# Tile 0's swapped x by engine copies, an order of first loads, and the logits in two further pieces

## What was changed

Tile 0's xS is written by three copies of ScalarE and three of VectorE, counted by a semaphore `first_swap`, and no longer by the DMA. The sync engine asks for the first logits and the first x, waits for those logits, and then asks for weight chunk 0, tile 1's x, weight chunk 1 and the remaining logits. The warm-up starts at `att` 9. VectorE makes tile 1's mixing operations 0 to 4 ahead of step 0. The remaining logits go in groups of 6 and 7 tiles, each with its own maximum, shift and exponential, and the exponentials stand behind the high part in their step.

```diff
--- before.py
+++ after.py
@@ -34,7 +34,8 @@
 KS = 3
 SLOT = KS * CW + WOC
 ATT_OPS = 17
-WARM_AT = 10
+WARM_AT = 9
+GROUPS = ((0, 3), (3, 9), (9, TILES))
 WARM_UP = (14, 6)
 TWO_PI = 2.0 * math.pi
 INV_2PI = 1.0 / TWO_PI
@@ -170,6 +171,7 @@
         tx_done = sem("tx_done")
         tx_hi = sem("tx_hi")
         tx_split = sem("tx_split")
+        first_swap = sem("first_swap")
         swap_in = [sem("swap_even_in"), sem("swap_odd_in")]
         gate_up, val_up = sem("gate_up"), sem("val_up")
         sig_done = sem("sig_done")
@@ -240,10 +242,10 @@
                              y1_dram[t]).then_inc(y1_in[parity], 16)
 
             load_x_start(0)
+            sp.wait_ge(logits_in[0], 16)
             load_w1(0)
+            load_x_start(1)
             load_w1(1)
-            swap_halves(0, 0)
-            load_x_start(1)
             sp.dma_start(gen_sb[:, first:], gen_v[:, first:]).then_inc(logits_in[1], 16)
             sp.wait_ge(w1_lo, CH)
             sp.wait_ge(wo1_lo, 2)
@@ -416,7 +418,7 @@
 
                 nc.scalar.activation(warm[:, n:n + 1], seed[:, :], function)
 
-            def step1(t, u, f, last=False, extra=None):
+            def step1(t, u, f, last=False, extra=None, after=None):
                 k = t * F1 + f
                 b = 2 * pair_of(u, f)
                 act.wait_ge(gate_up, k + 1)
@@ -434,14 +436,16 @@
                     output1_hi_b(t - 1)
                 act.wait_ge(prod_done, k + 1)
                 nc.scalar.activation(gh[:, f % RING, :], hid[:, f % RING, :], ACT.Copy).then_inc(hi1, 1)
+                if after:
+                    after()
                 if f == TPOS and not last:
                     transposed_hi(t + 1, 1 - u, 2 * pair_of(u, None))
 
-            def segment1(t, u, extra={}, then={}):
+            def segment1(t, u, extra={}, then={}, after={}, after_then={}):
                 for f in range(LAG1, F1):
-                    step1(t, u, f, extra=extra.get(f))
+                    step1(t, u, f, extra=extra.get(f), after=after.get(f))
                 for f in range(LAG1):
-                    step1(t + 1, 1 - u, f, extra=then.get(f))
+                    step1(t + 1, 1 - u, f, extra=then.get(f), after=after_then.get(f))
 
             def segment1_last(t, u, extra={}):
                 for f in range(LAG1, F1):
@@ -503,6 +507,10 @@
             split_wo1_hi(0)
             bring_table(ACT.Sigmoid, 1)
             transposed_hi(0, 0, 2)
+            act.wait_ge(tx_hi, 4)
+            nc.scalar.activation(xS[DB:, 0, 2, :], xT[0:DB, 0, 2, :], ACT.Copy).then_inc(first_swap, 1)
+            nc.scalar.activation(xS[DB:, 0, 0, :], xT[0:DB, 0, 0, :], ACT.Copy).then_inc(first_swap, 1)
+            nc.scalar.activation(xS[0:DB, 0, 0, :], xT[DB:, 0, 0, :], ACT.Copy).then_inc(first_swap, 1)
             for f in range(CH, 2 * CH):
                 split_w1_hi(f)
             step1(0, 0, 0)
@@ -510,17 +518,17 @@
             step1(0, 0, 1)
             step1(0, 0, 2)
 
-            def exp_of_rest():
-                act.wait_ge(shifted, 2)
-                nc.scalar.activation(tapw[:, EARLY:, :], tapw[:, EARLY:, :],
-                                     ACT.Exp).then_inc(exp_done, 1)
+            def exp_of(group):
+                a, b = (tile * HT for tile in GROUPS[group])
+                act.wait_ge(shifted, group + 1)
+                nc.scalar.activation(tapw[:, a:b, :], tapw[:, a:b, :], ACT.Exp).then_inc(exp_done, 1)
                 bring_table(ACT.Sigmoid, 2)
 
             segment1(0, 0, extra={4: lambda: split_w1_hi(8), 5: lambda: split_w1_hi(9),
                                   6: lambda: split_w1_hi(10), 7: lambda: split_w1_hi(11),
                                   9: lambda: split_wo1_hi(2)},
-                     then={1: exp_of_rest})
-            segment1(1, 1)
+                     after_then={1: lambda: exp_of(1)})
+            segment1(1, 1, after={11: lambda: exp_of(2)})
             with act.Fori(1, PAIRS - 1) as i:
                 segment1(i * 2, 0)
                 segment1(i * 2 + 1, 1)
@@ -625,8 +633,7 @@
 
             mix_two_ahead = {9: (0, 1, 2, 3), 10: (4,), 11: (5, 6)}
             mix_one_ahead = {0: (7,), 1: (8, 9), 2: (10,), 3: (11, 12), 4: (13,), 5: (14,), 6: (15,), 7: (16,)}
-            mix_in_first = {0: (0, 1, 2, 3), 1: (4, 5), 2: (6, 7), 3: (8, 9), 4: (10, 11), 5: (12, 13),
-                            6: (14, 15), 7: (16,)}
+            mix_in_first = {0: (5, 6), 1: (7, 8), 2: (9,), 3: (10, 11), 4: (12,), 5: (13,), 6: (14, 15), 7: (16,)}
 
             def step1(t, u, f, one_ahead=True, two_ahead=True, extra=None):
                 k = t * F1 + f
@@ -718,22 +725,20 @@
             nc.vector.memset(tsum[:, :], 0.0).then_inc(acc_free, 4)
             nc.vector.memset(prob[:, 0, :], 0.0).then_inc(y_stored, 16)
 
-            rest = slice(EARLY, PER_PART * HEADS)
-
-            def maximum(part, s):
-                dve.wait_ge(logits_in[part], 16)
-                nc.vector.tensor_reduce(tmax[:, 0:s.stop - s.start], tapw[:, s, :], AX.X,
-                                        ALU.max).then_inc(max_done, 1)
-
-            def shift(part, s):
-                n = s.stop - s.start
-                dve.wait_ge(max_done, part + 1)
-                nc.vector.tensor_tensor(tapw[:, s, :], tapw[:, s, :],
-                                        tmax[:, 0:n].unsqueeze(2).to_broadcast([P, n, TAPS]),
+            def maximum(group):
+                a, b = (tile * HT for tile in GROUPS[group])
+                dve.wait_ge(logits_in[min(group, 1)], 16)
+                nc.vector.tensor_reduce(tmax[:, 0:b - a], tapw[:, a:b, :], AX.X, ALU.max).then_inc(max_done, 1)
+
+            def shift(group):
+                a, b = (tile * HT for tile in GROUPS[group])
+                dve.wait_ge(max_done, group + 1)
+                nc.vector.tensor_tensor(tapw[:, a:b, :], tapw[:, a:b, :],
+                                        tmax[:, 0:b - a].unsqueeze(2).to_broadcast([P, b - a, TAPS]),
                                         ALU.subtract).then_inc(shifted, 1)
 
-            maximum(0, slice(0, EARLY))
-            shift(0, slice(0, EARLY))
+            maximum(0)
+            shift(0)
             dve.wait_ge(exp_done, 1)
             dve.wait_ge(halo_zero, 4)
             for o in range(3):
@@ -764,11 +769,19 @@
             dve.wait_ge(shared_taps, 3)
             nc.vector.tensor_tensor(mixed[:, :, :], mixed_first, shared[0], ALU.add).then_inc(att, 4)
             transposed_lo(0, 0, 2)
+            dve.wait_ge(tx_split, 4)
+            nc.vector.tensor_copy(xS[DB:, 0, 1, :], xT[0:DB, 0, 1, :]).then_inc(first_swap, 1)
+            nc.vector.tensor_copy(xS[0:DB, 0, 1, :], xT[DB:, 0, 1, :]).then_inc(first_swap, 1)
+            nc.vector.tensor_copy(xS[0:DB, 0, 2, :], xT[DB:, 0, 2, :]).then_inc(first_swap, 1)
+            for o in range(5):
+                mix_op(1, 1, o)
             for f in range(LAG1):
                 step1(0, 0, f)
 
-            segment1(0, 0, extra={10: lambda: maximum(1, rest)}, then={0: lambda: shift(1, rest)})
-            segment1(1, 1, extra={9: lambda: dve.wait_ge(exp_done, 2)})
+            segment1(0, 0, extra={10: lambda: maximum(1)}, then={0: lambda: shift(1)})
+            segment1(1, 1, extra={6: lambda: maximum(2), 9: lambda: dve.wait_ge(exp_done, 2),
+                                  10: lambda: shift(2)})
+            dve.wait_ge(exp_done, 3)
             with dve.Fori(1, PAIRS - 1) as i:
                 segment1(i * 2, 0)
                 segment1(i * 2 + 1, 1)
@@ -888,7 +901,10 @@
                 b = 2 * pair_of(u, f)
                 for n in range(len(gate_passes)):
                     if f == 0 and n == XT_PASSES:
-                        pe.wait_ge(swap_in[u], (t - u) * 16 + 32)
+                        if isinstance(t, int) and t == 0:
+                            pe.wait_ge(first_swap, 6)
+                        else:
+                            pe.wait_ge(swap_in[u], t * 16 + u * 16)
                     if f == TPOS and not last and n == len(gate_passes) - 1:
                         pe.wait_ge(prod_done, k)
                         pe.wait_ge(att, (t + 2) * ATT_OPS)
```

## The program it belongs to

```python
# x (2, 4096, 192), weight_gen (2, 4096, 8, 7)
w = exp(weight_gen - max over taps); w = w / (sum over taps + 1e-9)
out[b, s, h, g] = sum over k of w[b, s, h, k] * x_pad[b, s + k, h, g]   # 6 zeros ahead of each sequence
x = out.reshape(8192, 192)
x = (sigmoid(x @ w_gate) * (x @ w_val)) @ w_out      # 192 -> 1536 -> 192
h = x @ w_in                                         # 192 -> 2048
return (h * cos(h)) @ w_out2                         # 2048 -> 192
```

## Where the time went without the edit

| what | value |
|---|---|
| median of 3 runs | 1256.52 us (1255.97 to 1258.06) |
| profiled execution, its own time | 1258.62 us |
| span of the profile | 1256.3 us |
| TensorE matmuls busy | 1221.3 us (97%) |
| VectorE busy | 894.5 us (71%) |
| ScalarE busy | 749.8 us (60%) |
| GpSimd busy | 371.7 us (30%) |
| one step in the steady part, on the chain | 18 matmuls 2.04 us, 10 matmuls 1.13 us |
| VectorE: tap weights of tile 0 ready, mixed tile 0 ready | at 8.8 us, at 20.1 us |
| first transposes | at 21.7 us |
| maximum and shift of the remaining 13 tiles' logits | 3.17 us and 3.19 us |
| a table load of ScalarE | 1.28 us |
| DMA between 10 and 16 us | 188 GB/s |

### One profiled run, no edit

One profiled execution on the slowest core, in us unless ns is written; L12 is line 12 of the kernel. 1 busy time (PEld: TensorE's weight loads), 2 busy tenths in 40 slices (PEclk: granted clock), 3 DMA queues, 4 the chain that ended last, 5 costly groups with the idle time before them and its releaser, 6 DMA issues.

```text
span 1256.3 us, 24800 instructions
## 1 busy us (share of the span) xinstructions
PE 1221.3 (97%) x9000; PEld 1054.7 (84%) x9000; DVE 894.5 (71%) x1385; ACT 749.8 (60%) x1398; POOL 371.7 (30%) x295
## 2 busy tenths in 40 slices
PE   3889999999999999999999999999999999999998
PEld 2678888888888888888887999999999999999998
DVE  5897888888888888888767565566556555655664
ACT  2454444445444445444567777777777777777776
POOL 4200000000000000000134555555555555555555
PEclk9999999999999999999999999999999999999999
DMA  7515211222111222111401110110101001011100
GB/s 158 146 44 149 82 45 49 69 81 81 56 50 56 81 81 69 38 56 51 127 26 51 38 38 25 38 38 13 38 38 38 25 38 38 13 38 38 38 4 22
DMA packets 18491, 69.18 MB, mean 55 GB/s; under 512 B 1956, under 2 KB 5666, under 8 KB 18336
## 3 DMA queue, kind: packets, MB, share of 16 engines
q1 hardware_dynamic: 18464, 68.81, 17.9%
HBM read 37.34 MB, written 18.87 MB: 45 GB/s over the span
## 4 chain that ended last, share of the span: by engine, by line
PE 92%; DVE 4%; DMA 2%; issue 1%; ACT 1%; SPq 0%; DVEq 0%
PE up L811 29%; PE up L794 23%; PE acc L815 16%; PE acc L859 15%; PE acc L858 7%; DMA xS<-xT 1%; PE acc L855 1%; DVE gl L654 1%; DMA xs<-in_x_dram 1%; DVE hid L638 1%; PE up L867 1%; PE acc L856 0%; PE acc L940 0%; DVE tapw L731 0%; DVE tap_b L550 0%
## 5 line engine op out<-in xcount | busy, mean ns | idle before, releaser
L350 POOL TENSOR_TENSOR gl<-hid,gh 128x512 fp32r<-128x512 f32 x256 | 329.4, 1287 | 257.2 <-ACT gh L467 257.2
L680 DVE SCALAR_TENSOR_TENSOR hid<-up,tapw 128x512 f32<-128x512 f32 x256 | 177.0, 692 | 232.4 <-ACT tapw L456 226.2
L794 PE MATMUL up<-xT,w2h 128*128 128x512 f32 x768 | 259.9, 392 | 0.8 <-DVE hid L687 0.8
L456 ACT ACTIVATE tapw<-up 128x512 int32<-128x512 f32 x256 | 154.2, 603 | 153.5 <-PE up L794 153.4
L811 PE MATMUL up<-xS,w1h 64*128 64x512 f32 x1152 | 237.1, 388 | 2.6 <-DVE mixed L554 2.6
L423 ACT ACTIVATE hid<-up 128x512 f32<-128x512 f32 x192 | 114.9, 599 | 172.7 <-PE up L811 172.6
L436 ACT ACTIVATE gh<-hid 128x512 fp32r<-128x512 f32 x192 | 121.5, 633 | 148.7 <-DVE hid L638 148.6
L794 PE MATMUL up<-xT,w2l 128*128 128x512 f32 x512 | 200.7, 392 | 0.0
L811 PE MATMUL up<-xT,w1h 64*128 64x512 f32 x1152 | 196.2, 391 | 3.7 <-DVE hid L638 2.6
L815 PE MATMUL acc<-gh,wo 64*128 64x512 f32 x1152 | 196.5, 391 | 2.2 <-DVE y_a L597 2.2
L638 DVE TENSOR_TENSOR hid<-hid,up 128x512 f32<-128x512 f32 x192 | 131.3, 684 | 78.0 <-ACT hid L423 76.8
(11 more groups left out here) (83 smaller groups left out, 1840.9 us busy)
## 6 DMA issues: line engine op xcount, KB each, us to landing
xs<-in_x_dram SPq DMA_DIRECT2D x14, 960.0 KB
xS<-xT SPq DMA_DIRECT2D x32, 384.0 KB, 4.9
first_mlp_out<-outs SPq DMA_DIRECT2D x16, 768.0 KB, 3.3
xT<-first_mlp_out SPq DMA_DIRECT2D x16, 768.0 KB, 4.3
out_dram<-outs SPq DMA_DIRECT2D x16, 384.0 KB, 2.3
xs<-in_moe_w_out_dram SPq DMA_DIRECT2D x1, 1536.0 KB, 8.9
tapw<-in_weight_gen_dram SPq DMA_DIRECT2D x1, 1456.0 KB, 11.0
raw<-in_moe_w_gate_dram SPq DMA_DIRECT2D x3, 384.0 KB, 11.1
```

What stands on the lines that cost most here:

```text
L350: nc.gpsimd.tensor_tensor(gl[:, r, :], hid[:, r, :], gh[:, r, :], ALU.subtract).then_inc(lo2, 1)
L456: nc.scalar.activation(turns[:, f % 2, :], up[:, f % 4, :], ACT.Copy, bias=QUARTER).then_inc(turns_done, 1)
L680: nc.vector.scalar_tensor_tensor(hid[:, r, :], up[:, f % 4, :], QUARTER, turns[:, f % 2, :], op0=ALU.add, op1=ALU.subtract).then_inc(frac_ ...
L794: ins = nc.tensor.matmul(dst, w, xT[:, parity, part, :], start=n == 0, stop=n == len(passes) - 1)
```

## Measured

Faster: a run takes 0.77% less time than it did.

| | before | after |
|---|---|---|
| median | 1256.72 us (4 runs) | 1247.34 us (1246.43 to 1247.52, 4 runs) |
| ratio, 95% interval | | 0.9923 [0.9906, 0.994] |
| profiled execution, own time | 1258.62 us | 1247.35 us |
| span | 1256.3 us | 1245.3 us |
| TensorE matmuls busy | 1221.3 us (97%) | 1218.9 us (98%) |

The kernel became 9.4 us faster by the medians. The two spans lie 11.0 us apart, mainly because the profiled execution of before was 1.9 us above its median.

A forecast was written before the change was run, and what follows sets the result against it. TensorE, 97% busy, was taken to bound nearly all of the kernel, with gains in the first 95 us: 4.3 + 3.4 + 1.2 + 4.5 - 1.2 = 12.2 us, so 1244.3 us, range 1240.5 to 1248.5.

The forecast's parts named there:

- The early start: Up to tile 0's first sigmoid: it would start at 28.7 us instead of 32.98, a gain of 4.3 us.
- The first x no longer set the start: At the kernel's start: x, asked for alone, would no longer hold up VectorE's first mixing product, about 1.8 us.
- The warm-up, begun one operation earlier: Ahead of tile 0's transposes: TensorE's warm-up matmuls would cost about 0.9 us less.
- The swap by three copies of ScalarE: Ahead of step 0: copies on ScalarE and VectorE replace the 5.5 us of the DMA, saving some 3.5 us.
- The second weight chunk: Ahead of the first sigmoid: queued some 5 us behind tile 1's x, it would put that sigmoid at 28.7 us.
- Steps 0 to 8: Between these steps' sigmoids: 27.9 us would fall to VectorE's 24.5 with five mixing operations fewer, a gain of 3.4 us.
- The 1 to 1.5 us for the clock: Behind TensorE's idle slice near step 8: the clock's slow recovery would go, counted as 1.2 us in the sum.
- The logits in two pieces: Steps 9 to 16: each piece's exponential and shift is halved, 4.5 us back, less 1.2 us given back in tile 1.
- The slack: Steps 9 to 16: TensorE was taken to have about 3 us to spare at the product.
- the second pair of table loads: In tile 1: the added loads around another exponential would give back 1.2 us.

## Afterwards

### Why the prediction was right, and where its sum was wrong

The time fell inside the range (1247.34 us; 1244.3 was foretold, 1240.5 to 1248.5), and what it named for the first 60 us (a late x, the wait for the swap's DMA, a full VectorE, a low clock behind the idle time) is what the traces show. Several of its sizes there were off and made up for each other, which was luck. The gain was 9.4 us and not 12.2, or 11.0 in the profiled executions, mainly because one step failed: the exponential's new place behind the high part, part of the same change, was given no price.

**The main cause.** TensorE starts the MLP earlier and then waits less for VectorE: by the sigmoid of step 9 (steps are counted through the tiles, twelve to a tile) the changed kernel was 10.2 us ahead, of the 11.0 us between the two spans. Of these, 5.2 us were there at the first product (see below) and 5.0 us came in steps 0 to 9, where TensorE, 97% busy over the whole kernel, had been held up by VectorE, which made all seventeen mixing operations of the next tile between the steps. Five of them now run before step 0, while TensorE still waits. The time between the products of steps 0 and 8 fell from 27.86 to 24.42 us, and TensorE no longer stood half of the time at their end, so its granted clock stayed at 1.00 where it had been 0.66 (between 60 and 65 us before), which is worth 1.59 us more at the next step. With only this part undone the granted clock was 0.66 again behind the idle time, the kernel took 1252.1 us, 3.8 of the 9.4 us of gain were left, and in the trace it lay 5.0 us behind at step 13. The clock's two levels are 2.4 and 1.2 GHz; 0.66 is a mixture of them over the window.

**The early start, foretold as 4.3 us at the first sigmoid, measured as 7.3 there and as 5.2 at the first product.** The steps of this term were each off. The first x no longer set the start, foretold as 1.8 us and measured as 1.94 (8.69 us instead of 10.63). The warm-up, begun one operation earlier, was to cost 0.9 us less and cost the same: its 28 matmuls took 6.28 us instead of 5.41, and the transposes started 1.57 us behind the mixed tile, 1.56 before. The swap by three copies of ScalarE (0.61 to 0.63 us each) and three of VectorE (0.42 us each) was to save 3.5 us and saved 5.4: from the transposes to the first sigmoid 5.96 us passed instead of 11.32. TensorE's wait of 4.3 us went, and so did a low clock behind it that the prediction had left out (0.64 and 0.59 between 26 and 35 us before): from the first matmul behind the wait to the sigmoid 2.53 us had passed, now 1.48. The second weight chunk, which was to be late behind tile 1's x and to put the sigmoid at 28.7 us, landed at 24.0 us and held ScalarE for 0.52 us only, so the sigmoid started at 25.68 us; with the mixing operations alone put back this chunk landed at 25.5 us, so this part varies. But the first product came at 28.43 us, 2.75 us behind that sigmoid's start, because the five mixing operations ran into it. That VectorE would be late with them there was missing from the prediction. With the swap put back to a DMA alone the kernel took 1249.7 us, 3.2 us of the gain were lost, TensorE waited 4.35 us for it and the granted clock fell to 0.50. With the old order of the loads alone it took 1248.1 us, and the first product of the MLP was 0.8 us later though x was 2.2 us later. The earlier warm-up was not undone alone.

**Steps 0 to 8, foretold as 3.4 us between the sigmoids, measured as 1.3 there and as 3.4 between the products.** The sigmoids of steps 0 and 8 lay 27.86 us apart before and 26.54 us after, as the first one no longer told when VectorE was free; between the products 24.42 us were measured where 24.5 was said. So, counted by sigmoids, 2.1 us of this term's gain lie in the one before; both together were foretold as 7.7 us and measured as 8.6. That the size fits is in part luck: the five operations ahead of step 0 are the four short ones that make the tap weights and one product, 0.38, 0.18, 0.35, 0.39 and 1.24 us before, 2.5 us together. The other 0.9 us came from operations that did not move, about 0.5 us of it because they lost less time beside GpSimd (see the last section). The 1 to 1.5 us for the clock measured 1.59.

**The logits in two pieces, foretold as 4.5 us back and 1.2 us given back, measured in the traces as 1.1 back and 0.2 given back.** This is the step that failed. The prediction priced the halving, and gave no price to the exponential's move behind the high part of its step. Before, the next sigmoid came 7.14 us behind that of tile 1's second step, and after the change still 7.01 us, where 3.17 are normal: the move took back what the halving gave. Of the 1.1 us gained, 1.06 came two steps earlier, where the halved maximum no longer held a sigmoid up (3.17 us instead of 4.23).

Two runs that differ in the number of pieces alone show what halving is worth when the exponential stands ahead of the high part, as before the change. The next sigmoid came after 5.18 us with two pieces and 7.15 with one, and by step 16 the two pieces were 4.4 us ahead: close to the 4.5 us foretold. The kernels took 1245.5 and 1250.3 us. The changed kernel, in two pieces but behind the high part, took 1247.3 us and was 2.6 us later at step 16 than the one with two pieces ahead of it; by the medians this difference is 1.3 us, less than the intervals can tell apart. Three things about the stall bear on it.
- Only the exponential halves (2.63 to 1.33 us). The two table loads of 1.28 us do not, so the stay on ScalarE is 4.05 us (71.61 to 75.66 us) and is now made twice. The Trainium skill, page "ScalarE: Activation LUTs", section "What ACT_TABLE_LOAD costs", gives about 1283 ns for a load, which this trace confirms, and a drain of about 1380 ns with every switch, which it does not show: the exponential starts 1.30 us after the load's start and the next operation 1.29 us after the second one's.
- It starts later: the step that failed. Behind the high part, which waits for the product, which waits for VectorE's shift, it began 2.96 us behind the sigmoid; before, the table load began 0.60 us behind its sigmoid. Put back ahead of the high part, still in two pieces, it began 0.62 us behind, and the stretch of three steps fell from 14.07 to 10.77 us.
- The slack was read at one wait of several. The step behind the exponential also frees the last tile's accumulator, and there the slack is 1.2 us: the sigmoid was 3.84 us late and TensorE stood for 2.65 us. The clock then fell to a mean of 0.77, so the stretch lost 4.55 us in all. Yet this wait is not the only one: with the exponential two steps later it was gone and TensorE lost as much by waits for the product and for the mixed tile (2.3 us), at 1246.7 us.

What the second pair of table loads gives back, foretold as 1.2 us, is less sure: 0.2 us between steps 16 and 28 against the kernel before, 0.55 us between the two runs with the exponentials ahead of the high part. It may be small because the DMA swap of tile 2 held TensorE 1.6 us in the trace of before and 0.3 in that after, at the same step at which the second exponential now stalls anyway: two stalls at one place, of which one hides the other. This was not tried.

**The sum by the traces**: 5.18 + 3.44 + 1.59 + 1.11 - 0.20 = 11.1 us, the 11.0 us of the two spans. The parts undone one at a time cost 2.25 (swap), 0.79 (loads), 5.00 (mixing) and 0.96 us (logits) by step 13, together 9.0 of the 11.2 us of lead there. By the medians they cost 3.2, 1.6, 5.6 and 3.9 us, together 14.3 us, more than the 9.4 us of the whole change, so how far they overlap stays open.

### What to carry to other kernels

Where one engine is full for a stretch and stands idle ahead of it, move its independent work into the idle time; check what it then delays: here 2.1 of the 7.3 us by which the first sigmoid came earlier went into a late first product. Cutting a long operation in two shortens the stall only by what really halves, so count the table loads. Price its place as well as its length: here 2.3 us of later start undid 2.0 us of shorter stay. And look at every wait behind it (here an accumulator's release), not only at the nearest consumer. Match the two traces step by step before you explain a total: five numbers gave the whole gain here.

### What the runs showed that was not expected

VectorE's operations grow when GpSimd works beside them. The timeline of the changed kernel, both engines:

```profile
24.57 4.79 POOL L312 TENSOR_TENSOR w1l<-raw,w1h 128x384 fp32r<-128x384 f32 x4 [4.94 <-ACT w1h L362]
24.60 1.03 DVE L570 TENSOR_SCALAR tsum<-tsum 128x32 f32<-128x32 f32 x1
...
26.85 1.66 DVE L558 TENSOR_TENSOR mixed<-xs,prob 128x768 f32<-128x768 f32 x1
...
30.58 1.72 POOL L318 TENSOR_TENSOR wo<-raw,wo 128x512 fp32r<-128x512 f32 x1 [1.22 <-ACT wo L366]
...
31.09 1.76 DVE L661 TENSOR_TENSOR gl<-hid,gh 128x512 fp32r<-128x512 f32 x1
...
35.23 0.69 DVE L661 TENSOR_TENSOR gl<-hid,gh 128x512 fp32r<-128x512 f32 x1
```

The low part (L661) took 1.76 us beside a GpSimd operation that had started 0.51 us before it, and 0.69 us without one (35.23). It ended at 32.85 us, 0.55 us after GpSimd's at 32.30, as if it had waited for that and then ran at nearly its own speed. The addition of 1e-9 to 128x32 elements took 1.03 us in the changed kernel, started just behind a GpSimd operation, and 0.18 us before, when GpSimd stood still; the first mixing product took 1.66 us, where it takes 0.95 alone. The Trainium skill, page "SBUF — State Buffer", section "SBUF: two separate sides", says that VectorE and GpSimd share a pair of ports which whoever starts first holds for its whole instruction, for a VectorE operation with two inputs in SBUF when the GpSimd operation reads SBUF too. This trace agrees for the low part, which has two inputs in SBUF. Work moved into "idle" time of VectorE thus met GpSimd's weight splitting.

The start varies from run to run: the first x was there in time for VectorE's first product at 8.69 or 8.71 us in four profiled executions with the new order of loads, but at 9.26 and at 10.49 us in two others.

The DMA swap of tile 2 is the least steady part of the kernel. It held TensorE 1.6 us in the trace of before, and 0.3, 1.5, 1.0, 3.1, 1.4, 1.1 and 0 us in those of the changed kernel and the experiments in their order; behind the wait of 3.1 us the granted clock was 0.57 for 4 us.
